# Delta-rule attention, ELU network and top-2 experts on one core: block copies, key products, masks and GpSimd's columns rearranged ahead of the first solve

**Trace summary.** One profiled execution on the slowest core, in us unless ns is written; L12 is line 12 of the kernel. 1 busy time (PEld: TensorE's weight loads), 2 busy tenths in 40 slices (PEclk: granted clock), 3 DMA queues, 4 the chain that ended last, 5 costly groups with the idle time before them and its releaser, 6 DMA issues.

```text
span 1167.8 us, 27581 instructions
## 1 busy us (share of the span) xinstructions
PE 1120.8 (96%) x10792; PEld 1074.0 (92%) x10792; DVE 647.3 (55%) x1552; ACT 482.9 (41%) x1084; POOL 366.1 (31%) x386
## 2 busy tenths in 40 slices
PE   6788989999999999999999999999999999999996
PEld 5786878888999999999999999999999999999995
DVE  8868877863465646565565647533434343434342
ACT  4546655884343333433333345423333333333331
POOL 7558996452002021020202102322223232322223
PEclk9999999999999999999999999999999999999999
DMA  7553756655996010110101011472424242424221
GB/s 144 138 127 98 178 129 165 164 159 213 367 360 228 21 58 32 34 41 20 41 20 41 15 50 64 172 233 75 169 71 173 77 166 85 158 99 142 61 70 53
DMA packets 83014, 137.60 MB, mean 118 GB/s; under 512 B 11082, under 2 KB 70450, under 8 KB 81882
## 3 DMA queue, kind: packets, MB, share of 16 engines
q1 hardware_dynamic: 68906, 88.37, 26.2%
q0 software_dynamic: 12992, 28.75, 7.7%
q10 hardware_dynamic: 1008, 18.97, 4.3%
HBM read 82.35 MB, written 53.77 MB: 117 GB/s over the span
## 4 chain that ended last, share of the span: by engine, by line
PE 74%; DVE 1%; issue 0%; ACT 0%; POOL 0%; ACTq 0%; POOLq 0%
PE ps_x L1466 18%; PE ps_x L1556 18%; PE ps_h L1455 17%; PE ps_h L1534 17%; PE ps_r L1514 2%; PE ps_r L1505 2%; DVE hg L1874 0%; ACT hg L1664 0%; POOL out_dram L1421 0%; DVE w_parts L1837 0%; PE ps_r L1573 0%; DVE x_raw L1867 0%; PE ps_r L1483 0%; ACT yT_d L1682 0%; PE ps_r L1481 0%
## 5 line engine op out<-in xcount | busy, mean ns | idle before, releaser
L1556 PE MATMUL ps_x<-hg,w_parts 128*128 128x400 f32 x1152 | 230.3, 346 | 0.0
L1466 PE MATMUL ps_x<-w_parts,hg 128*128 128x400 f32 x1152 | 229.6, 345 | 0.0
L1455 PE MATMUL ps_h<-xg,w_parts 128*128 128x384 f32 x1152 | 222.3, 338 | 0.0
L1534 PE MATMUL ps_h<-xg,w_parts 128*128 128x400 f32 x1116 | 220.7, 345 | 1.1 <-DVE w_parts L1837 1.1
L1466 PEld LDWEIGHTS ps_x<-w_parts,hg 128*128 128x128 f32 x1152 | 209.6, 188 | 0.0
L1874 DVE SCALAR_TENSOR_TENSOR hg<-ps_h,hg 128x400 fp32r<-128x400 f32 x128 | 73.5, 574 | 243.7 <-ACT hg L1664 243.2
L1534 PEld LDWEIGHTS ps_h<-xg,w_parts 128*128 128x128 f32 x1116 | 202.6, 188 | 4.2 <-issue 3.1
L1455 PEld LDWEIGHTS ps_h<-xg,w_parts 128*128 128x128 f32 x1152 | 204.0, 188 | 2.5 <-DVE elu_parts L1731 2.5
L1556 PEld LDWEIGHTS ps_x<-hg,w_parts 128*128 128x128 f32 x1152 | 206.1, 188 | 0.0
L1401 POOL DMA_INDIRECT xs_scratch<-x,rows_now x48 | 49.5, 1032 | 393.3 <-DVE rows_now L1811 294.0
L1664 ACT ACTIVATE hg<-ps_h 128x400 fp32r<-128x400 f32 x128 | 64.7, 505 | 256.6 <-PE ps_h L1534 256.6
(11 more groups left out here) (176 smaller groups left out, 1349.5 us busy)
## 6 DMA issues: line engine op xcount, KB each, us to landing
xs_scratch<-pads SPq DMA_DIRECT2D x2, 5502.0 KB, 41.8
x_rows<-xs_scratch SPq DMA_DIRECT2D x17, 614.1 KB
kqT<-in_kqT_dram SPq DMA_DIRECT2D x48, 192.0 KB, 4.1
carried<-in_w_dram ACTq DMA_DIRECT2D x3, 3072.0 KB, 11.3
w_raw<-in_w_dram ACTq DMA_DIRECT2D x3, 3072.0 KB, 11.6
xs_scratch<-pads SPq DMA_DIRECT2D x6, 1375.5 KB, 17.0
out_dram<-pads SPq DMA_DIRECT2D x1, 4800.0 KB, 30.3
xs_scratch<-pads SPq DMA_DIRECT2D x6, 786.0 KB, 8.8
```

Source lines behind the costliest of these rows:

```text
L1455: mm = nc.tensor.matmul(ps_h[f % 2][:, 0:TB], wi[:, 1 - a, k, f * P:(f + 1) * P], xr[:, b, k, :], start=(i == 0), stop=(i == len(passes) - 1))
L1466: mm = nc.tensor.matmul(ps_x[t][:, 0:DG], act_r[:, f % RING, a, t * P:(t + 1) * P], wo[:, b, f, :], start=(f == 0 and i == 0), stop=(f == ...
L1534: mm = nc.tensor.matmul(ps_h[f % 2][:, 0:TR], w1, xg[:, b, k, :], start=(m == 0), stop=(m == len(passes) - 1))
L1556: mm = nc.tensor.matmul(ps_y[k][:, 0:TR], w2r[i][:, a, s, k * P:(k + 1) * P], hg[:, s % RING, b, :], start=(s == 0 and m == 0), stop=(s == ...
```

**Timings so far.**

| | before |
|---|---|
| median of 3 runs | 1174.57 us (1172.03 to 1174.61) |
| the profiled execution's own time / its span | 1169.66 / 1167.8 us |
| busy: PE, DVE, ACT, POOL | 96%, 55%, 41%, 31% of the span |
| first solve of the loop (PE L595) | 83.8 us after the start |
| last solve of the loop | 269.9 us |

**Reference program.**

```python
def _attn_ref(q, k, v, beta):                       # 4 x 8 x 768 x 48
    k_n = k / (np.linalg.norm(k, axis=-1, keepdims=True) + 1e-06)
    state = np.zeros((B, H, D, D))
    for t in range(S):
        y[:, :, t] = np.einsum('bhd,bhde->bhe', q[:, :, t], state)
        v_old = np.einsum('bhde,bhd->bhe', state, k_n[:, :, t])
        state = state + bt[:, :, :, None] * np.einsum('bhd,bhe->bhde', k_n[:, :, t], v[:, :, t] - v_old)
    return y
# then: h = x @ w_in; g = elu(h); x = g @ w_out
# then: gates, noisy top 2 of 8 experts, relu(x @ w1[e]) @ w2[e], weighted and summed
```

**Patch.** Blocks 4 to 7 are still made as 64 x 64 products, but ScalarE copies all 128 partitions at once and then the two odd quarters over it (three copies for four); blocks 8 to 11 are made as 32 x 32 products (twice the matmuls) and taken in one copy. The key products of the first two chunks are made one each behind blocks 4, 5, 6 and 7, and GpSimd masks them only when VectorE has scaled group 0. VectorE does 8 columns of group 0 in place of 10 before it turns to group 1. The gate weights are turned with blocks 7 to 11 in place of 5 to 11. GpSimd does columns 0 to 18 of group 1 ahead of the loop in place of 0 to 13, and group 2 begins with eight columns in `columns(3)`, where three stood. TensorE's fillers (`keep_clock`) begin with row 26 in place of 29. Loads of keys and values are issued earlier, and the placing of group 2 moves into pair 7.

```diff
-PREPARED = 10
-KEEP_BUSY = 29
+PREPARED = 8
+KEEP_BUSY = 26
 EARLY_BLOCKS = 4
-GATE_WITH = {5: (0,), 6: (1,), 7: (2,), 8: (3, 4, 5), 9: (6, 7, 8), 10: (9, 10, 11), 11: (12, 13, 14, 15)}
-POOL_COLUMNS = ((1, 0, 14),), ((1, 14, 21),), ((1, 21, 28),), ((1, 28, 31), (2, 0, 3)), ((2, 3, 12),), ((2, 12, 19),), ((2, 19, 26),), ((2, 26, 31),)
+WIDE_BLOCKS = 8
+GATE_WITH = {7: (0, 1), 8: (2, 3, 4), 9: (5, 6, 7), 10: (8, 9, 10, 11), 11: (12, 13, 14, 15)}
+POOL_COLUMNS = (((1, 0, 19),), ((1, 19, 25),), ((1, 25, 31),), ((2, 0, 8),), ((2, 8, 14),), ((2, 14, 19),), ((2, 19, 25),),
+                ((2, 25, 31),))
...
 # sync: loads
+            sp.wait_ge(chunk_done, 1)
+            load_kT(4)
...
             sp.wait_ge(chunk_done, 3)
-            load_kT(4)
+            load_kT(5)
...
+            sp.wait_ge(chunk_done, 5)
+            load_kT(6)
+            load_kT(7)
+            sp.wait_ge(chunk_done, 6)
+            load_v(0)
+            load_v(1)
+            sp.dma_start(wgn, w_gn).then_inc(wgn_loaded, 16)
...
 # gpsimd
             pool.wait_ge(masks_cleared, 1 + 2 * (NR - 1 + 2))
+            pool.wait_ge(scaled[0], GSETS + 1)
...
 # tensor: diagonal_blocks
-                for q in range(NR):
-                    pe.wait_ge(quarter_taken[q], i if i >= EARLY_BLOCKS else max(i - 1, 0))
+                free = i if i > EARLY_BLOCKS else max(i - 1, 0)
+                if free:
+                    pe.wait_ge(blocks_taken, copies_before(free))
+                    pe.wait_ge(quarters_taken, quarters_before(free))
...
+                    else:
+                        for r in range(NR):
+                            to = block_at(g, r)
+                            for h in range(2):
+                                k_u = kT[heads(h), i % KT_BUFS, ca // QP, a, rows_of(r)]
+                                mm = nc.tensor.matmul(blocks_of(i)[rows_of(to), h, ca, 0:BLK], k_u, k_u, start=True, stop=True)
...
-                if i == 3:
-                    products_of_keys(0, 0)
-                if i == 4:
-                    for n, c in (0, 1), (1, 0), (1, 1):
-                        products_of_keys(n, c)
+                if EARLY_BLOCKS <= i < WIDE_BLOCKS:
+                    products_of_keys((i - EARLY_BLOCKS) // 2, i % 2)
                 gate_work(i)
...
 # scalar: take_blocks
-                for q in range(2 if i < EARLY_BLOCKS else NR):
+                to = gram[:, i * 2 * H:(i + 1) * 2 * H, :].rearrange("p (ca h) j -> p h ca j", h=2)
+                if i >= EARLY_BLOCKS:
+                    nc.scalar.activation(to, blocks_of(i)[:, :, :, 0:BLK], ACT.Copy).then_inc(blocks_taken, 1)
+                    if i < WIDE_BLOCKS:
+                        act.wait_ge(blocks_taken, copies_before(i) + 1)
+                for q in (0, 1) if i < EARLY_BLOCKS else (1, 3) if i < WIDE_BLOCKS else ():
                     to, blocks = quarter_of(i, q)
-                    nc.scalar.activation(to, blocks, ACT.Copy).then_inc(quarter_taken[q], 1)
+                    nc.scalar.activation(to, blocks, ACT.Copy).then_inc(blocks_taken, 1)
...
-                if i == 3:
+                if i == EARLY_BLOCKS:
                     root_of(0)
-                    take_products(0, 0)
-                if i == 4:
-                    for n, c in (0, 1), (1, 0), (1, 1):
-                        take_products(n, c)
-                if i == 7:
+                if EARLY_BLOCKS <= i < WIDE_BLOCKS:
+                    take_products((i - EARLY_BLOCKS) // 2, i % 2)
+                if i == WIDE_BLOCKS - 1:
                     root_of(1)
...
 # vector, in the loop over pairs m
+                if m == 7:
+                    place(2, 0)
                 residuals(a, 2)
...
-                if m in (6, 7):
-                    place(2, m - 6)
+                if m == 7:
+                    place(2, 1)
```

More of the change, by code:

```diff
@@ L161, in attention_outputs @@
         chunk_done = sem("chunk_done")
-        quarter_taken = sems("quarter_taken", NR)
+        blocks_taken, quarters_taken = sem("blocks_taken"), sem("quarters_taken")
         to_lanes = sem("to_lanes")
@@ L224, in quarter_of, with copies_before, quarters_before @@
             return to, blocks_of(i)[rows_of(q), :, :, q % 2 * BLK:(q % 2 + 1) * BLK]
+        def copies_before(i):
+            return 2 * min(i, EARLY_BLOCKS) + 3 * min(max(i - EARLY_BLOCKS, 0), WIDE_BLOCKS - EARLY_BLOCKS) + max(i - WIDE_BLOCKS, 0)
+        def quarters_before(i):
+            return 2 * min(i, EARLY_BLOCKS)
         def kept_keys(n, c, h):
@@ L369, in _ @@
             load_kqT(1)
[L370 to L379, removed]
+            sp.wait_ge(chunk_done, 5)
[5 more added lines that the diff above has]
+            sp.dma_start(wgn, w_gn).then_inc(wgn_loaded, 16)
+            for i in range(WIDE_BLOCKS, NIT // 2 + 1):
+                for f in chunks_with(i - 1):
                     load_output_weights(f)
+                if i < NIT // 2:
+                    sp.wait_ge(chunk_done, i - 1)
+                    load_kT(i)
             sp.wait_ge(kqT_cleared, DEEP)
@@ L495, in diagonal_blocks @@
                     pe.wait_ge(products_cleared, 1)
-                for q in range(NR):
-                    pe.wait_ge(quarter_taken[q], i if i >= EARLY_BLOCKS else max(i - 1, 0))
+                free = i if i > EARLY_BLOCKS else max(i - 1, 0)
+                if free:
+                    pe.wait_ge(blocks_taken, copies_before(free))
+                    pe.wait_ge(quarters_taken, quarters_before(free))
                 for ca in range(2 * NP):
                     g, a = ca // QP % NG, ca % QP
[L501 to L505, removed]
+                    if i < WIDE_BLOCKS:
+                        for r in range(2):
+                            to = (r + g) % 2
+                            for h in range(2):
+                                k_u = kT[heads(h), i % KT_BUFS, ca // QP, a, r * PADH:(r + 1) * PADH]
+                                mm = nc.tensor.matmul(blocks_of(i)[to * PADH:(to + 1) * PADH, h, ca], k_u, k_u,
+                                                      start=True, stop=True)
+                    else:
+                        for r in range(NR):
+                            to = block_at(g, r)
+                            for h in range(2):
+                                k_u = kT[heads(h), i % KT_BUFS, ca // QP, a, rows_of(r)]
+                                mm = nc.tensor.matmul(blocks_of(i)[rows_of(to), h, ca, 0:BLK], k_u, k_u, start=True, stop=True)
                 mm.then_inc(chunk_done, 1)
@@ L542, in products_of_keys @@
                 if n == 0 and c == 0:
-                    for q in range(NR):
-                        pe.wait_ge(quarter_taken[q], EARLY_BLOCKS)
+                    pe.wait_ge(blocks_taken, copies_before(EARLY_BLOCKS))
+                    pe.wait_ge(quarters_taken, quarters_before(EARLY_BLOCKS))
                 elif n < 2:
@@ L640, in _ @@
                 diagonal_blocks(i)
-                if i == 3:
-                    products_of_keys(0, 0)
-                if i == 4:
-                    for n, c in (0, 1), (1, 0), (1, 1):
-                        products_of_keys(n, c)
+                if EARLY_BLOCKS <= i < WIDE_BLOCKS:
+                    products_of_keys((i - EARLY_BLOCKS) // 2, i % 2)
                 gate_work(i)
-            for q in range(NR):
-                pe.wait_ge(quarter_taken[q], NIT // 2)
+            pe.wait_ge(blocks_taken, copies_before(NIT // 2))
             gate_columns(FT1 - 1)
@@ L887, in take_blocks @@
                     to, blocks = quarter_of(i, q)
-                    nc.vector.tensor_copy(to, blocks).then_inc(quarter_taken[q], 1)
+                    nc.vector.tensor_copy(to, blocks).then_inc(quarters_taken, 1)
             def to_set_lanes(g, sets):
                 for s in sets:
-                    for q in range(NR):
-                        dve.wait_ge(quarter_taken[q], (s + 1) * BLK // (2 * H))
+                    i = (s + 1) * BLK // (2 * H)
+                    dve.wait_ge(blocks_taken, copies_before(i))
+                    dve.wait_ge(quarters_taken, quarters_before(i))
                     nc.vector.transpose(lane_a[:, s].rearrange("p i j -> p (i j)"),
```

**Estimate beforehand.** ScalarE's chain with TensorE was taken to set the start, and TensorE to fill the loop. Chain net -7.9 us, fillers +2.4, so first solve 5.5 us earlier; predicted 1168.8 us, range 1162.5 to 1174.0.

**Effect.** The edit saved 0.9% of the run time.

The changed kernel took 1161.79 us (median of 7 runs, 1158.27 to 1165.63), the kernel before 1172.13 us (7 runs, 1170.28 to 1174.61): ratio 0.991, 95% interval 0.9889 to 0.993. In a second group of runs the ratio was 0.9902 (0.9888 to 0.9915). So it is faster by 0.9 to 1.0%, 10.3 us by the first pair of medians, where 5.8 us were forecast from 1174.57 us.

A forecast was written before the change was run, and what follows sets the result against it.

The forecast's parts named there:

- The start: Before the loop over chunk pairs: first solve near 78.2 us, 5.5 us earlier, reaching the kernel's end almost whole.
- root of group 1: ScalarE's chain before the loop: from 43 us to about 35.5 us, as blocks up to 7 come sooner (-7.8 us).
- end of the gates' copy: End of ScalarE's chain, alternating with TensorE, before the loop: net 7.9 us earlier, from 80.6 to 72.7 us.
- VectorE's chain: Before the loop, up to turning back group 0: ends near 69.5 us instead of 74.9, no longer the concern.
- smaller copies of blocks 8 to 11: ScalarE's chain before the loop: copies of 2.43 us per block shrink to one of 0.6 us (-7.2 us).
- gate work: ScalarE's chain before the loop: two more gate chunks come behind the root of group 1 (+3.6 us).
- block 8: ScalarE's chain before the loop: block 8 is no longer waiting behind the root of group 1 (+2.5 us).
- narrower matmuls: ScalarE and TensorE's chain before the loop: narrower matmuls cost about 1 us.
- The fillers: TensorE just before the first solve: all late work, fourteen instructions at 5.5 us against eight at 3.14 us (+2.4 us).
- the step that failed: Loop of chunk pairs: TensorE busy 19.75 us of 20, so an earlier start reaches the end almost whole.
- GpSimd's lead: In the loop: GpSimd being ahead in group 1 may save about one us.
- The way to slower: Key loads crowd, TensorE idles some five us before gate work, 1.2 GHz into the loop; near 1179 us; slower 0.09.

**Why the forecast had the direction and missed the size.**

The forecast was 5.8 us less, in a range that began at 1162.5 us; the kernel took 1161.79 us, 10.3 us less. The gain has two causes. The loop of chunk pairs starts 4.6 to 6.6 us earlier (83.8 and 84.1 us before, 79.2 and 77.4 us after), and GpSimd no longer runs late inside it. With GpSimd's new columns alone the kernel before went from 1172.69 to 1166.19 us with an unchanged start; with the old columns put back the changed kernel went from 1161.16 to 1164.85 us. So the columns hold 3.7 to 6.5 us of the gain, by the order in which the parts are put in, and the rest of the change 5.0 to 7.8 us.

**The start: right, in part by terms that cancel.** The forecast put the first solve at 78.2 us, and it came at 79.21 and 77.44 us. Its stations held: root of group 1 at 35.5 us (measured 35.76 and 35.32; the term is written as 7.8 us, and from 43.0 us it is 7.5), end of the gates' copy at 72.7 us (74.2 and 73.2), VectorE's chain done at 69.5 us and not the last (70.2 and 69.8). That the chain of ScalarE and TensorE sets the start, and not VectorE's inversion, is shown by making blocks 8 to 11 in three copies again: VectorE was done at 69.5 us, no later than in the changed kernel, and the first solve came at 81.1 us, 1.9 to 3.7 us later. The reverse shows it too: with two gate chunks turned ahead of the root VectorE was done at 70.2 us, and the first solve came at 76.44 us.

**Which part pays was not split rightly.** From the root to the copy of the gates the forecast had four terms: 7.2 us less for the smaller copies of blocks 8 to 11, 3.6 and 2.5 us more for gate work and for block 8, and 1 us more for narrower matmuls, 0.1 us less together. It took 0.8 and 0.2 us more. But with three copies for every block, which by copies and matmuls should cost 6 us, this stretch grew by 2.7 and 3.3 us only. So the copies saved less than was forecast, and something set against them cost less too; which, no run shows. The order of the key products was not given a term of its own: with all of them behind block 4 VectorE waits 5.49 us for block 7, the first solve moved to 83.66 us and the time to 1166.69 us (ratio 0.9955 against 0.9902). The earlier loads and VectorE's two columns fewer were not tried alone.

**The fillers: priced near, their use missed.** They were called late work at 2.4 us. They cost 1.1 to 1.9 us more than the eight of before (4.28 and 5.06 us against 3.14). But from the first solve to the first outputs it took 15.4 to 15.7 us with them, 16.3 us before, and 19.8 us with the last filler only (two instructions), because TensorE entered the loop at a little over half pace: sixteen solve matmuls took 0.85 us, against 0.51 us. This is the lower of its two levels, 1.2 and 2.4 GHz, by the pace of the rows: where the granted clock reads 0.50, 48 such matmuls took 1.53 us, and 0.95 us at the higher pace, nearly the same relation. The column of the granted clock reads 1.00 here, and the level is inferred from the pace. The Trainium skill, page "TensorE: Matmul & The Clock Gate", part 1, says that the array runs at the one level when it has been idle and at the other when busy; the trace agrees in that there are two paces, 0.85 and 0.51 us.

**The loop: the step that failed.** The forecast read one window, 120 to 140 us, in which TensorE was busy 19.75 of 20 us, took the whole loop to be bound by TensorE, and allowed GpSimd's lead about 1 us. At 170 to 175 us of the same trace TensorE was busy 2.54 of 5 us: VectorE waited 2.27 us for values that GpSimd had not scaled yet, TensorE stood 2.49 us, and of the 5 us behind it about 3 ran at a granted clock of 0.50 (0.66 in the mean). A second trace showed the same (2.21 us and 0.66). The term measured 6.5 us on the kernel before (1166.19 against 1172.69 us) and 3.7 us in the changed kernel (1161.16 against 1164.85 us with the old columns), not 1. A wait of 2.3 us read by itself is a fifth of a per cent; with the clock behind it the step from one chunk's outputs to the next was 3.0 us longer, and the norms below come on top. These account for some 4.5 of the 6.5 us.

**What GpSimd's lateness cost besides.** The norms of group 2 on VectorE ran beside GpSimd's columns in the kernel before, and a step took 0.82 us where it took 0.19 us beside GpSimd's last, short columns; the steps together took 1.0 us less with the new columns, a wait of TensorE of 1.04 us for VectorE went, and the outputs of that pair came 1.5 us earlier. The same slowing was known from the masks (1.04 against 0.22 us a step, 4.13 against 2.36 us for two scalings), and was looked for only there. The Trainium skill, page "SBUF — State Buffer", section "SBUF: two separate sides", says that VectorE and GpSimd take turns at a shared pair of ports, for a whole instruction, when VectorE has two inputs in SBUF (and GpSimd reads SBUF) or is in a two-port mode. The trace agrees: the steps in SBUF were slowed, while the elimination with one input in PSUM kept its pace (a step of 384 elements took 0.55 us with GpSimd idle and 0.56 us beside its columns).

**The way to slower: did not come.** It was that crowded key loads leave TensorE idle ahead of the gate work and the loop then runs at the lower clock. Waits for key loads were 0.7 us at most. TensorE did stand 3.6 us before the gate work; but the first key products of the loop took 0.88 us, so the loop ran at the higher pace from there on. The granted clock of 1.00 beside the stop says nothing, as it reads 1.00 where the pace is half too.

**What stays open.** Steps that are up to 3 us longer between chunks 16 and 18, in some executions of either kernel, in which TensorE stops with no wait named in the records; why the columns are worth 6.5 us in one kernel and 3.7 us in the other; and the last 2 us of the 6.5, for which no rows are named.

**What to carry to other kernels.**

Before calling a stage bound by an engine, read that engine's busy time in windows over the whole stage: one full window says nothing of the next, and a stop of 2.5 us there had some 3 us at half the granted clock behind it. A helper engine's busy share does not say whether it is late: GpSimd was busy 4.6 us of 5 with the old columns and with the new ones. Compare the time from one piece of work that others wait for to the next (19.6 and 18.7 us, then 15.5 and 13.8 us) with the time of the round that needs it (15 to 16 us), and move side work to where the helper waits for data anyway. When a part is to make an engine faster, ask which input its next wait is for: holding GpSimd's masks back was worth nothing in the kernel before (1171.64 against 1170.91 us), where VectorE then stood 5.48 us for block 7.

**What the runs showed of the hardware.**

- The granted clock of the records and the pace of the matmuls can differ: with one filler left, the same sixteen key products took 1.56 us at 86.7 us and 0.88 us at 89.6 us, both at a granted clock of 1.00.
- After stops of 2.49 and 3.03 us in the loop the granted clock fell to 0.50 and was back at 1.00 within 5 us of TensorE's next matmul.
- TensorE stops inside groups of independent matmuls for up to 1.6 us with no wait named. In the loop these stops add up to 1.5 and 3.1 us in the two traces of before and to 3.9 and 4.2 us in those of the changed kernel; they also cut the groups of 128 short instructions of the narrow key blocks (1.34 us).
- Fourteen identical fillers took 4.03 to 5.06 us in different executions, which alone moves the start by 1 us.
- Small steps of VectorE in SBUF (128 x 64) took 0.22 us alone and 0.82 to 1.17 us beside GpSimd.
